# Issuing the third expert's weight loads before the last four gathers are noted as arrived

**Profiler page.** The page is one execution under the profiler, slowest core; times in us unless marked ns, Lnnn a source line. Parts: engine busy times, 40 slices in busy tenths (PEclk is TensorE's granted clock), DMA queues, the critical chain, the costliest instruction groups (busy, mean ns, idle before and its releaser), DMA issues. The chain is left out here.

```text
span 852.1 us, 13178 instructions
## 1 busy us (share of the span) xinstructions
PE 787.9 (92%) x3962; PEld 602.9 (71%) x3963; DVE 418.7 (49%) x725; ACT 356.8 (42%) x613; POOL 344.2 (40%) x375
## 2 busy tenths in 40 slices
PE   5799998999989989999999999999679979999995
PEld 4666575665656657888788888888568757778774
DVE  5678777877878756554443353433431211122120
ACT  5576666567676755443322242222112213233221
POOL 6455758566486770000466665620063000000133
PEclk9699999999999999999999999999669999999999
DMA  8438578595868764320677878776867999400992
GB/s 199 148 132 294 197 230 272 208 331 188 277 221 301 273 212 149 99 75 0 210 244 250 267 250 304 250 295 248 345 200 211 427 443 420 172 0 25 425 405 81
DMA packets 79211, 197.71 MB, mean 232 GB/s; under 512 B 31551, under 2 KB 41791, under 8 KB 72002
## 3 DMA queue, kind: packets, MB, share of 16 engines
q1 hardware_dynamic: 73986, 121.71, 42.8%
q0 software_dynamic: 5184, 75.50, 22.4%
HBM read 123.78 MB, written 74.45 MB: 233 GB/s over the span
## 5 line engine op out<-in xcount | busy, mean ns | idle before, releaser
L650 PEld LDWEIGHTS probs_turned_ps<-identity,probs 128*128 128x128 f32 x576 | 65.6, 141 | 77.9 <-ACT probs_t L353 29.3
L378 ACT ACTIVATE probs<-probs,low 128x768 f32<-128x768 f32 x96 | 90.0, 938 | 68.5 <-DVE probs L501 68.0
L650 PE MATMUL probs_turned_ps<-identity,probs 128*128 128x128 f32 x576 | 100.3, 284 | 14.0 <-DVE probs_t L508 8.6
L987 PE MATMUL h_ps<-x_hi,ring 128*128 128x512 f32 x336 | 113.1, 397 | 0.0
L501 DVE TENSOR_SCALAR_CACHE_REDUCE probs<-work_ps 128x768 f32<-128x768 f32 x96 | 91.1, 950 | 38.6 <-PE work_ps L585 36.7
L904 ACT ACTIVATE act_f<-act_f,scale_bias 128x512 f32<-128x512 f32 x48 | 39.2, 816 | 168.1 <-DVE act_f L959 168.1
L585 PE MATMUL work_ps<-k,q 128*128 128x384 f32 (+1 forms) x384 | 94.6, 372 | 8.1 <-ACT k L373 6.9
L304 POOL TENSOR_TENSOR w_parts<-w_raw,w_parts 128x1024 fp32r<-128x1024 f32 x41 | 97.5, 2377 | 7.5 <-POOL w_parts L301 7.5
L1354 DVE TENSOR_TENSOR in_place<-ht_ps,h_hi 128x512 fp32r<-128x512 f32 x32 | 22.1, 692 | 152.1 <-ACT h_hi L1241 152.1
L1423 PE MATMUL h_ps<-ring,xg_hi 128*128 x256 | 85.6, 416 | 6.3 <-DMA ring<-w_split 3.6
L808 POOL CAST ring<-attn_t 128x512 fp32r<-128x512 f32 x48 | 32.6, 679 | 142.0 <-DMA attn_t<-in_moe_w_dram 142.0
(11 more groups left out here) (194 smaller groups left out, 1316.2 us busy)
## 6 DMA issues: line engine op xcount, KB each, us to landing
ring<-w_split POOLq DMA_DIRECT2D x16, 4096.0 KB, 17.3
w_split<-w_parts SPq DMA_DIRECT2D x40, 1024.0 KB, 5.2
w_raw<-in_moe_w_dram SPq DMA_DIRECT2D x40, 512.0 KB, 6.1
attn_t<-in_moe_w_dram SPq DMA_DIRECT2D x48, 256.0 KB, 3.0
w_split<-ring SPq DMA_DIRECT2D x48, 256.0 KB, 2.1
w_split<-attn_t SPq DMA_DIRECT2D x48, 256.0 KB, 2.5
w_raw<-in_moe_w_in_dram SPq DMA_DIRECT2D x16, 256.0 KB, 2.8
w_raw<-in_moe_w_out_dram SPq DMA_DIRECT2D x16, 256.0 KB, 3.0
```

Source lines behind the costliest of these rows:

```text
L378: act.activation(probs[e][:, t, :], probs[e][:, t, :], ACT.Exp, bias=low[e][:, t:t + 1], scale=-1.0, accum_out=sums[e][:, t:t + 1]).then_i ...
L650: op = pe.transpose(pt[c][:, P * t:P * t + P], probs[e][:, 3 * c + t, P * block_no:P * block_no + P], identity[:])
L987: op = pe.matmul(h_ps[f % 2][:], weights(f, z)[:, 0, cols], x[:, a, :], start=a == 0 and (z, x) == (0, x_hi), stop=a == KD - 1 and z == 1)
```

**Starting point.**

- median of 3 executions: 854.13 us (851.99 to 855.14)
- the profiled execution's own time: 853.89 us
- its span in the trace: 852.1 us
- PE (TensorE matmul) busy: 787.9 us, 92% of the span
- DVE, ACT, POOL busy: 418.7, 356.8, 344.2 us
- HBM traffic over the span: 233 GB/s
- loads `ring<-w_split`, issued by POOL: 16, 4096.0 KB each, 17.3 us to landing (median)
- share of the chain that ended last: PE 21%, DMA `ring<-w_split` 4%

**Task.**

```python
def _moe2_ref(x, w_gate, w1, w2):          # x [1536, 512], w1 [8, 512, 1024], w2 [8, 1024, 512]
    logits = x @ w_gate
    expert_idx = np.argmax(logits, axis=1)
    ...                                    # gate_w: softmax probability of the chosen expert
    for e in range(E):
        mask = expert_idx == e
        xe = x[mask]
        h = np.maximum(xe @ w1[e], 0.0)
        ye = h @ w2[e]
        out[mask] = gate_w[mask, None] * ye
    return out
```

**Patch.** After the last gather POOL now waits for the plan of tiles, reads its registers and goes through both halves of expert 2 (its waits for freed places, then the issues of the loads). Only before the loads of expert 3 (`e == RING + 1`) does it wait for the last four gathers and raise `x_there` for them. No instruction is added or taken away.

```diff
--- before.py
+++ after.py
@@ -1183,12 +1183,14 @@
                 pool.indirect_dma_start(xg[:, DM * t:DM * t + DM] if t else x_at[0][:], None, x2_dram[:, :],
                                         bass.IndirectOffsetOnAxis(rows_in[:, t:t + 1], 0),
                                         bounds_check=N).then_inc(gathered[t % 4], 16)
-            for t in range(T_MAX - 3, T_MAX + 1):
-                landed(t)
 
             pool.wait_ge(planned, 1)
             total = pool.value_load(plan[0:1, 2, T_PAD - 1:T_PAD], min_val=T_ALL, max_val=T_MAX)
             for e in range(RING, E):
+                if e == RING + 1:
+
+                    for t in range(T_MAX - 3, T_MAX + 1):
+                        landed(t)
                 for half, freed in ((0, h_ready), (1, y_ready)):
                     at = E * half + e - RING
                     count = pool.value_load(plan[0:1, 2, at:at + 1], min_val=1, max_val=2 * T_MAX + 1)
```

**Forecast.** The prediction took the row of 4 MB weight loads to set the end up to 696.47 us, with everything behind following TensorE. Starting it 3.0 us earlier gave 854.1 - 3.0 = 851.1 us, range 849.4 to 853.2 us.

**Effect.** Run time stayed within half a per cent, down by 0.33%.

The changed kernel takes 851.49 us (median of 16 executions, 849.9 to 854.19), the kernel before 854.54 us (median of 16 beside them). The medians differ by 3.05 us; the ratio is 0.9967, 95% interval 0.9956 to 0.9978, which is 1.9 to 3.8 us faster. The profiled execution took 850.02 us, span 848.3 us. Lines of the changed kernel behind L1190 are numbered two higher.

What follows compares the result with a forecast made beforehand.

Steps and rivals of the forecast that it cites:

- Up to TensorE's last wait for weights the row sets the end, and behind it TensorE: Expert stage from 674.7 us: weight loads set the end up to 696.47 us; behind that no TensorE wait of that size.
- The first load will go out 0.6 us behind its product, 3.0 us sooner: POOL's first 4 MB load: issued at 650.2 us instead of 653.22, after the first expert's last up product at 649.55 us.
- The second load stays where it is, held by its product, and the first bridges the time until then: Second 4 MB load: still held to 656.6 us; the first, over 9 us of transfer, keeps the loads unbroken.
- All landings come 3.0 us sooner: Weight loads of the later experts: with loading unbroken, every one lands 3.0 us earlier.
- Of the waits 1.50 us vanishes, and the last ends at 693.4 us: TensorE's waits of 1.50, 3.65 and 1.48 us for weights: the first goes, the last ends at 693.4 instead of 696.47 us.
- The stretch of lower clock has slack and gives nothing: TensorE at granted clock 0.72 over 686 to 692 us: slack before the next load, so no further gain.
- Taking the notes out of the gap gives the 3 us: POOL before the first load: moving four arrival notes later, two register reads left there, starts the load 3.0 us earlier.
- The other side, lower clock on the path and 856 us,: Down products behind 693 us: lower clock eats the 3.0 us and up to 2 us more; no chance of its own given.

**Why the prediction was right.**

The time was forecast at 851.1 us and measured at 851.49 us, within the range and within 0.5% of the kernel before, as held likeliest. The forecast gain was 3.0 us; the medians of 16 differ by 3.05 us, with an interval of 1.9 to 3.8 us. The other 0.4 us is the start of the sum: the kernel before was put at 854.1 us from three executions and took 854.54 us in sixteen. In what follows, the row is the unbroken run of 4 MB weight loads that POOL issues from the third expert on, and the notes are its waits for the last four gathers with the signal that each has landed. The mark is the end of the first expert's last up product, which frees the place of the first load. The steps, in short:

- *Up to TensorE's last wait for weights the row sets the end, and behind it TensorE.* Shown. This is the main cause: POOL issued the first 4 MB load of the row 0.60 us behind the up product that frees its place instead of 3.66 us, the DMA engines filled 3 us in which they had moved nothing, and TensorE's last wait for weights ended 2.85 us sooner (44.06 instead of 46.91 us behind that product). With this load held back to 7.05 us and the rest of the change in place, the same wait ended at 50.52 us and the kernel took 856.9 us: the end follows the start of the row one for one. From the last wait to the end of the span the kernel took 155.6 us before and 155.8 us after. The first of the waits before began at 675.3 us (676.80 less 1.50) and not at 674.7, which changes nothing in the sum.
- *The first load will go out 0.6 us behind its product, 3.0 us sooner.* It went out 0.60 us behind, 3.06 us sooner. The 0.6 us was taken from the second load, which had always waited for a product and nothing else.
- *The second load stays where it is, held by its product, and the first bridges the time until then.* Shown: with the four notes put between the two loads the kernel took 851.5 us, as with the change. The third load, which waits for the first to land, went out 12.8 us behind the first whether the second was issued 3.4 us behind it (before) or 6.5 us (after), and 12.9 us with 1.1 us between them (held back), so they are served in the main one after the other. In one of six traces it was 1.5 us later, which moved no later landing; the cause is open. The Trainium skill says in "DMA: Bandwidth & Descriptors", section "Two DMAs through the same engine are not ordered", that within one queue of one DMA engine descriptors start in order; the landings agree with that.
- *All landings come 3.0 us sooner.* Close: the last wait ended 2.85 us sooner. The second load landed 24.0 us behind the first issue instead of 23.7 (673.01 and 676.95 us, where a waiting load is released). Where these 0.2 us went is open. It need not be the last gathers, still under way when the first load went out: in the kernel with the first load held back they had long landed, and it was 24.0 us as well.
- *Of the waits 1.50 us vanishes, and the last ends at 693.4 us.* The wait vanished, and the last ended at 692.51 us. The 0.9 us under the forecast is luck of this execution: the mark came 1.11 us sooner than before, and over six traces it lay between 648.3 and 650.6 us, which is scatter and no effect of the change.
- *The stretch of lower clock has slack and gives nothing.* Right for this change: behind the wait of 2.48 us a window of 6 us still shows a granted clock of 0.78, and a wait of 1.47 us follows that swallows it. It isn't free for good. With the third expert's down weights loaded only by half (2 MB instead of 4), the wait ahead of those up products was gone, they ran at 1.00 and were through 1.56 us sooner, and this time only 0.29 us of wait followed: 846.49 us.
- *Taking the notes out of the gap gives the 3 us.* This step was too simple. The prediction named two register reads in the same gap, left them there and put them at nothing. With the reads moved ahead of the notes and the notes left ahead of the load, the load went out 2.08 us behind the product and the kernel took 852.9 us: 1.58 us were the reads with the wait for a plan that had long been there, all held back behind the landing, and 1.48 us the landing and the notes. That the sum came out even so is because the reorder removes both: the reads now run ahead of the up product's end.
- *The other side, lower clock on the path and 856 us,* didn't come about: behind the last wait, at 695 to 700 us, the clock is 1.00 before and after.

The rate of the row can be read off: loads are released every 9.72 us (673.01, 682.73 and 692.46 us, each released by a landing), which for 4,194,304 bytes is 431 GB/s. The Trainium skill gives in "DMA: Bandwidth & Descriptors", section "Anatomy of one DMA — SWDGE (gpsimd) path", a fit of 2.0 us plus the bytes over 436 GB/s for a load issued in this way; for 4 MB that is an estimate of 11.6 us. This case's first load took 12.8 us from the start of its issue to the release of the load that waits for it, 1.2 us more than the estimate, and here the measurement decides; the slope of the fit agrees with the 431 GB/s of the row.

**What to carry to other kernels.**

Where an engine is short of data behind a row of transfers that keeps the DMA engines full, look for the first transfer of the row and ask what it waits for. Here 6.45 us of its start made 6.46 us at the end of the row, as long as TensorE still waited there, while the second transfer could be issued 1.1 to 6.5 us behind the first without moving that end by more than 0.2 us. On the engine that issues such a row, everything that others will want only much later belongs behind the first issue. Here that was the notes of four gathers, of which one was wanted over 150 us on and three, for tiles that this run doesn't have, not at all. What waits for nothing, here register reads, belongs ahead of any wait. An idle time that the profile puts down to "issue" can be a wait that had ended earlier, with other work behind it; reordering the two shows which is which.

**What the runs showed of the hardware that was not expected.**

- A wait of TensorE can cost more than its length. Behind one of 2.48 us (and of 3.65 us before) the granted clock left 2.4 GHz for 1.2 GHz for part of the up products: it was 0.50 between 684 and 686 us and 0.78 on average over the 6 us from 684 us on, and the up products of that tile took 8.26 us instead of 6.70. When the wait was gone, the clock stayed at 1.00. With the first load held back such a stretch also followed waits of 4.12 and 2.09 us (0.66 over 681 to 686 us, 0.72 over 691 to 697 us). Behind the waits of 0.83 and of 1.45 to 1.56 us none did.
- Two 4 MB loads issued 1.09 us apart by the same engine landed 11.1 us apart, the first in 12.9 us, about as fast as with the second 6.5 us behind it (12.8 us).
- Two register reads on POOL, with a wait for something long there, took 1.58 us when they stood behind the landing of a gather. With the reads ahead of the wait for that landing, the load went out sooner by this much.
